# Attention, soft experts and a feed-forward on one core: the first chunk of the feed-forward ahead of the branch, its flag by GpSimd

### What is the reference?

```python
x = attention(q, k, v)                  # 4 x 8 heads, window 32, 32 global tokens
# soft mixture: 32 slots, 8 experts, N = 2176 tokens
logits = x @ phi
slot_out = experts(softmax(logits, 0).T @ x)
x = softmax(logits, 1) @ slot_out       # 2176 x 512
# feed-forward: 512 -> 2048 -> 512
h = x @ w_in
g = h - tanh(h)
out = g @ w_out
```

### What was edited?

All 16 steps of chunk 1 run ahead of the branch, which now stands between chunk 1 and chunk 2. The maxima of P are taken by VectorE from the high half of P in SBUF, one each behind steps 8 to 11, and the maximum over them behind step 12. GpSimd makes the flag from them by its all-partition maximum, behind its last low half. The transpose and the last maximum are gone. In the first main step the tiles are taken in the order 0, 1, 3, 2. The branch for large h begins chunk 1 anew, with its counters moved.

```diff
-        EARLY_H, EARLY_SQUARES, EARLY_G = 6, 5, 3
+        EARLY_H, EARLY_G, EARLY_USED, EARLY_OUT = NC + 3, NC, NC - 1, CHUNKS[0]
...
                 low_half(c)
+            pool.wait_ge(pmax_ready, 1)
+            nc.gpsimd.partition_all_reduce(pall[:, 0:1], pmax[:, 4:5], P, RMAX).then_inc(flag_ready, 1)
...
                 elif i == 1 and c == 6:
                     pe.wait_ge(P_halves_ready, 4)
-                    pe.wait_ge(flag_ready, 1)
                 else:
                     pe.wait_ge(g_ready, NC * i + c - 3 + done)
                 pe.matmul(cols(h_bank(i, c), width), Pst[:, P * c:P * c + P], c_cols(i, width),
...
+                for t in (0, 1, 3, 2) if c == 0 and i == 1 else range(tiles):
                     if c == 0:
                         pe.wait_ge(out_copied, tiles_before(i - 1) + t + 1)
                     if c == 0 and i == 1:
...
             def feed_forward(general):
-                for i in range(1, NCH + 1):
-                    chunk(i, CHUNKS[i - 1], CHUNKS[i] if i < NCH else 0, general,
-                          EARLY_G if i == 1 and not general else 0)
+                for i in range(1 if general else 2, NCH + 1):
+                    chunk(i, CHUNKS[i - 1], CHUNKS[i] if i < NCH else 0, general)
...
             spread(3)
-            for c in range(EARLY_G):
-                hidden(1, c + 3, 512)
-                main(1, c, 4, False)
-                if c == 1:
-                    pe.wait_ge(P_halves_ready, 4)
-                    pe.wait_ge(pmax_ready, 1)
-                    pe.transpose(cols(7, P)[0:1, :], pmax[:, 4:5], ident).then_inc(pmax_turned, 1)
+            chunk(1, CHUNKS[0], CHUNKS[1], False)
             pe.wait_ge(flag_ready, 1)
             big = pe.value_load(flag_bits)
             with pe.If(big < SMALL_BITS):
                 feed_forward(False)
             with pe.Else():
-                for t in range(4):
-                    pe.matmul(cols(t, 512), gg[2][:, P * t:P * t + P], wlo_first[:, 2, :], start=False, stop=True)
-                pe.wait_ge(square_ready, NC + EARLY_SQUARES)
-                pe.wait_ge(negtanh_ready, NC + EARLY_G)
                 for c in range(3):
                     hidden(1, c, 512, True)
                 feed_forward(True)
...
             act.wait_ge(slot_out_ready, 2)
             high_half(4)
-            for c in range(3, EARLY_SQUARES):
+            for c in range(3, NC):
                 squares(1, c, 512)
-                high_half(c + AHEAD)
-            def results(i, t):
-                act.wait_ge(out_ready, tiles_before(i) + t + 1)
+                if c + AHEAD < NC:
+                    high_half(c + AHEAD)
...
             act.wait_ge(flag_ready, 1)
             big = act.value_load(flag_bits)
             with act.If(big < SMALL_BITS):
-                chunk(1, 4, 0, EARLY_SQUARES)
                 with act.Fori(2, 4) as i:
                     chunk(i, 4, 4)
                 chunk(4, CHUNKS[3], 4)
                 chunk(5, CHUNKS[4], CHUNKS[3])
+                results(5, 0)
...
+            MAX_AT = (8, 9, 10, 11)
             def halves_P(n):
                 dve.wait_ge(P_high_ready, n + 1)
-                nc.vector.tensor_reduce(pmax[:, n:n + 1], cols(SPREAD_BANK[n], 512), AX.X, ALU.max,
-                                        apply_absolute_value=True).then_inc(pmax_parts_ready, 1)
-                if n == 3:
-                    dve.wait_ge(pmax_parts_ready, 4)
-                    nc.vector.tensor_reduce(pmax[:, 4:5], pmax[:, 0:4], AX.X, ALU.max).then_inc(pmax_ready, 1)
                 nc.vector.scalar_tensor_tensor(out=Pst[:, 512 * n:512 * n + 512],
                                                in0=Ph[:, 512 * n:512 * n + 512].bitcast(F32),
                                                scalar=cst[:, C_SELP:C_SELP + 1], in1=cols(SPREAD_BANK[n], 512),
                                                op0=ALU.mult, op1=ALU.add).then_inc(P_halves_ready, 1)
+            def max_P(n):
+                nc.vector.tensor_reduce(pmax[:, n:n + 1], Ph[:, 512 * n:512 * n + 512].bitcast(F32), AX.X, ALU.max,
+                                        apply_absolute_value=True).then_inc(pmax_parts_ready, 1)
...
             halves_P(3)
             times_h(1, 2, 512)
             difference(1, 2, 512)
-            dve.wait_ge(pmax_turned, 1)
-            nc.vector.tensor_reduce(pall[0:1, 0:1], cols(7, P)[0:1, :], AX.X, ALU.max).then_inc(flag_ready, 1)
+            times_h(1, 3, 512)
+            for c in range(3, NC):
+                if c + 1 < NC:
+                    times_h(1, c + 1, 512)
+                difference(1, c, 512)
+                if c in MAX_AT:
+                    max_P(MAX_AT.index(c))
+                elif c == MAX_AT[-1] + 1:
+                    dve.wait_ge(pmax_parts_ready, 4)
+                    nc.vector.tensor_reduce(pmax[:, 4:5], pmax[:, 0:4], AX.X, ALU.max).then_inc(pmax_ready, 1)
             dve.wait_ge(flag_ready, 1)
-            def chunk(i, tiles, after, first=0):
-                for c in range(first, NC):
...
             big = dve.value_load(flag_bits)
             with dve.If(big < SMALL_BITS):
-                times_h(1, EARLY_G, 512)
-                chunk(1, 4, 4, EARLY_G)
+                times_h(2, 0, 512)
                 chunk(2, 4, 4)
                 chunk(3, 4, CHUNKS[3])
                 chunk(4, CHUNKS[3], CHUNKS[4])
                 chunk(5, CHUNKS[4], 0)
+                last_result(False)
             with dve.Else():
```

More of the change, by code:

```diff
@@ L247, in program @@
             "so_copied", "soT_ready", "soT_copied", "P_parts_ready", "P_parts_copied", "P_ready", "P_high_ready", "P_halves_ready"))
-        pmax_parts_ready, pmax_ready, pmax_turned, flag_ready = (sem(n) for n in ("pmax_parts_ready", "pmax_ready", "pmax_turned", "flag_ready"))
+        pmax_parts_ready, pmax_ready, flag_ready = (sem(n) for n in ("pmax_parts_ready", "pmax_ready", "flag_ready"))
         w_high_first_ready, w_low_first_ready, last_copied = sem("w_high_first_ready"), sem("w_low_first_ready"), sem("last_copied")
@@ L780, in main @@
                 lo = wlo_first[:, c, :] if c < 4 else wlo[:, c, :]
-                for t in range(tiles):
+                for t in (0, 1, 3, 2) if c == 0 and i == 1 else range(tiles):
                     if c == 0:
@@ L795, in main, with chunk @@
                     mm.then_inc(g_used, 1)
-            def chunk(i, tiles, after, general, first=0):
-                for c in range(first, NC):
+            def chunk(i, tiles, after, general):
+                for c in range(NC):
                     if c + 3 < NC:
@@ L958, in _, with results, chunk @@
             high_half(4)
-            for c in range(3, EARLY_SQUARES):
+            for c in range(3, NC):
                 squares(1, c, 512)
-                high_half(c + AHEAD)
-            def results(i, t):
-                act.wait_ge(out_ready, tiles_before(i) + t + 1)
+                if c + AHEAD < NC:
+                    high_half(c + AHEAD)
+            def results(i, t, general=False):
+                act.wait_ge(out_ready, tiles_before(i) + t + 1 + (EARLY_OUT if general else 0))
                 act.wait_ge(out_stored[t], 16 * i)
                 nc.scalar.copy(oo[t][:], cols(t, 512)).then_inc(out_copied, 1)
-            def chunk(i, tiles, before, first=0):
-                for c in range(first, NC):
+            def chunk(i, tiles, before):
+                for c in range(NC):
                     squares(i, c, P * tiles)
-                    if not before and c + AHEAD < NC:
-                        high_half(c + AHEAD)
                     if c == 2:
@@ L978, in chunk_general @@
                 for t in range(before):
-                    results(i - 1, t)
+                    results(i - 1, t, True)
                 for c in range(NC):
@@ L994, in _ @@
                 chunk(5, CHUNKS[4], CHUNKS[3])
+                results(5, 0)
             with act.Else():
-                for c in range(EARLY_SQUARES + AHEAD, NC):
-                    high_half(c)
                 act.wait_ge(negtanh_ready, NC + EARLY_G)
@@ L1004, in _ @@
                 chunk_general(5, CHUNKS[4], CHUNKS[3])
-            results(5, 0)
+                results(5, 0, True)
         @block.vector
@@ L1217, in _, with chunk @@
             difference(1, 2, 512)
-            dve.wait_ge(pmax_turned, 1)
-            nc.vector.tensor_reduce(pall[0:1, 0:1], cols(7, P)[0:1, :], AX.X, ALU.max).then_inc(flag_ready, 1)
+            times_h(1, 3, 512)
[8 more added lines that the diff above has]
+                    nc.vector.tensor_reduce(pmax[:, 4:5], pmax[:, 0:4], AX.X, ALU.max).then_inc(pmax_ready, 1)
             dve.wait_ge(flag_ready, 1)
-            def chunk(i, tiles, after, first=0):
-                for c in range(first, NC):
+            def chunk(i, tiles, after):
+                for c in range(NC):
                     if c + 1 < NC:
@@ L1236, in chunk_general @@
                     at_step = DG * (NC * (i - 1) + c)
```

(19 more changed lines are left out.)

### What does the profiler show before the change?

The page is one execution under the profiler, slowest core; times in us unless marked ns, Lnnn a source line. Parts: engine busy times, 40 slices in busy tenths (PEclk is TensorE's granted clock), DMA queues, the critical chain, the costliest instruction groups (busy, mean ns, idle before and its releaser), DMA issues.

```text
span 325.5 us, 7775 instructions
## 1 busy us (share of the span) xinstructions
PE 312.6 (96%) x2969; PEld 221.5 (68%) x2969; DVE 208.2 (64%) x428; ACT 138.1 (42%) x290; POOL 64.0 (20%) x60
## 2 busy tenths in 40 slices
PE   7899999999999998999989999999999999999995
PEld 4476777777777784233432688888888888888884
DVE  3788988988988466411335876666666666566573
ACT  1366656766766441001216545252225222533531
POOL 0443443434434000000002986100000000000000
PEclk9999999999999999999999999999999999999999
DMA  7999999999997895799999400030003000300202
GB/s 224 379 370 335 325 372 410 375 381 395 373 405 263 322 401 198 304 359 424 410 387 386 181 0 2 0 130 0 2 0 129 2 0 0 130 3 0 97 2 73
DMA packets 19664, 69.56 MB, mean 214 GB/s; under 512 B 4016, under 2 KB 5552, under 8 KB 16048
## 3 DMA queue, kind: packets, MB, share of 16 engines
q1 hardware_dynamic: 19632, 69.14, 56.8%
HBM read 64.41 MB, written 4.46 MB: 212 GB/s over the span
## 4 chain that ended last, share of the span: by engine, by line
PE 85%; DVE 9%; issue 4%; ACT 1%; DVEq 1%
PE ps L791 18%; PE ps L788 18%; PE ps L515 7%; PE ps L560 5%; PE ps L765 5%; PE ps L690 4%; PE ps L718 4%; DVE sc L1039 3%; PE ps L552 3%; PE ps L531 3%; PE ps L571 2%; PE ps L506 2%; PE ps L525 2%; PE ps L623 2%; PE ps L546 2%
## 5 line engine op out<-in xcount | busy, mean ns | idle before, releaser
L791 PE MATMUL ps<-wlo,gg 128*128 128x512 f32 x204 | 80.5, 395 | 0.0
L788 PE MATMUL ps<-whi,gg 128*128 128x512 f32 x204 | 80.3, 394 | 0.0
L1194 DVE SCALAR_TENSOR_TENSOR nt<-uu,ps 128x512 f32<-128x512 f32 (+2 forms) x80 | 48.5, 607 | 49.4 <-ACT uu L943 48.4
L943 ACT ACTIVATE uu<-ps 128x512 f32<-128x512 f32 (+2 forms) x80 | 42.8, 536 | 84.8 <-PE ps L765 81.3
L425 POOL TENSOR_TENSOR sc<-sc,mx 128x640 f32<-128x640 f32 x32 | 40.1, 1253 | 62.7 <-DVE mx L1044 62.7
L1205 DVE TENSOR_TENSOR gg<-nt,ps 128x512 fp32r<-128x512 f32 (+2 forms) x80 | 48.0, 601 | 0.1
L788 PEld LDWEIGHTS ps<-whi,gg 128*128 128x128 f32 x204 | 38.4, 188 | 8.8
L791 PEld LDWEIGHTS ps<-wlo,gg 128*128 128x128 f32 x204 | 38.4, 188 | 8.0
L1039 DVE TENSOR_TENSOR sc<-ps,cst 128x640 f32<-128x640 f32 x32 | 26.2, 819 | 8.1 <-PE ps L515 7.9
L765 PE MATMUL ps<-cT,Pst 128*128 128x512 f32 (+2 forms) x80 | 29.0, 366 | 0.6 <-DVE gg L1205 0.5
L560 PEld LDWEIGHTS ps<-vv,eT 128*64 128x64 f32 x512 | 18.7, 137 | 13.4 <-issue 11.0
(11 more groups left out here) (115 smaller groups left out, 377.2 us busy)
## 6 DMA issues: line engine op xcount, KB each, us to landing
w<-moe_w SPq DMA_DIRECT2D x12, 2048.0 KB, 10.9
vv<-v_t SPq DMA_DIRECT2D x8, 1170.0 KB, 7.8
w<-moe_w SPq DMA_DIRECT2D x8, 1024.0 KB, 11.1
kT<-k_t SPq DMA_DIRECT2D x16, 416.0 KB, 6.4
out<-oo SPq DMA_DIRECT2D x17, 256.0 KB, 2.2
qT<-q_t SPq DMA_DIRECT2D x16, 256.0 KB, 7.7
win<-moe_w_in SPq DMA_DIRECT2D x4, 1024.0 KB, 15.8
wout<-moe_w_out SPq DMA_DIRECT2D x4, 1024.0 KB, 14.6
```

Of the source, the lines that this page charges most:

```text
L788: pe.matmul(o, g, hi, start=(c == 0), stop=False)
L791: mm = pe.matmul(o, g, lo, start=False, stop=(c == NC - 1))
L943: nc.scalar.activation(uu[c % 2][:, 0:width], cols(h_bank(i, c), width), ACT.Square, scale=(1.0 / 3) ** 0.5).then_inc(square_ready, 1)
L1194: nc.vector.scalar_tensor_tensor(out=nt[c % 2][:, 0:width], in0=uu[c % 2][:, 0:width], scalar=1.0, in1=cols(h_bank(i, c), width), op0=ALU. ...
```

### What were the times without the change?

| what | us |
|---|---|
| median of 3 runs | 328.35 |
| the profiled execution: its own time | 327.37 |
| its span, first to last instruction | 325.5 |
| TensorE busy | 312.6 (96%) |
| VectorE busy | 208.2 (64%) |
| ScalarE busy | 138.1 (42%) |
| GpSimd busy | 64.0 (20%) |
| granted TensorE clock, mean | 1.000 |
| one product by a high half (L788) | 0.395, 272 of them |
| VectorE: product L1194, sum L1205, mean | 0.607, 0.601 |
| ScalarE: square L943, mean | 0.536 |
| DMA engines busy, 168 to 186 us | 86% |
| DMA engines busy, 186 to 219 us | 9% |

### What happened to the run time?

The edit hardly moved the run time (-0.47%).

| | before | after |
|---|---|---|
| median, us (13 runs each) | 327.23 | 325.66 |
| the profiled execution: own time, span | 327.37, 325.5 | 325.23, 323.4 |
| chunk 1, from its first main product to that of chunk 2 | 35.28 | 33.47 |
| of it: first to fourth main step | 8.01 | 6.29 |
| fourth main step to chunk 2 | 27.27 | 27.18 |

After to before is 0.9953, with a 95% interval of 0.9931 to 0.9975: 1.6 us faster, where 329.2 us had been forecast. The 13 runs of before include the 3 known at the time of the prediction, whose median was 328.35.

The account below looks back on a forecast made before the run. TensorE was taken to bound the kernel from the feed-forward's first main step on. From 328.35 us: chunk 2 2.2 late, 1.7 gained, 0.5 lost on balance, plus 0.3 for the loop's entry, gave 329.2 us, range 326.5 to 331.8.

Parts of the forecast that it names:

- the 2.5 us that the prediction put on it: GpSimd's flag ahead of chunk 2: chunk 2 starts 2.2 us late, plus 0.3 for the loop's entry.
- The gain: First to fourth main step of chunk 1: maxima, transpose and wait leave TensorE's path, 1.7 us gained.
- a wait of 0.81 us: Wait behind the last maximum, before the fourth main step; counted within the 1.7 us gained.
- The maxima at steps 8 to 11: Chunk 1: a maximum fits in, as VectorE's product and sum take 0.6 to 0.7 us each of 2.10.
- The chain behind the flag: Between flag and chunk 2: branch 0.8 us, a square 0.6, two products and a sum 2.1.
- The load of GpSimd's other code: Behind GpSimd's last low half, from 202.6: about 8 us, making chunk 2 2.2 us late.
- The row of 10.05: GpSimd's standstill of 10.05 us on changing back to ordinary operations; at that cost chunk 2 starts 4.2 us late, 330.9 in all.
- The loop's entry behind the same flag: Ahead of chunk 2: the loop's entry now stands behind the flag too and costs 0.3 us.
- The two terms, 2.2 and 0.3: Ahead of chunk 2: its start 2.2 us late by the 8 us load, and 0.3 for the loop's entry.
- strongest other way: Ahead of chunk 2: load 6 us or less, flag by 209, branch hidden in a step's slack, 326.7 us.
- the estimate had been 327.1 us: Whole kernel, with the Trainium skill's load of 5.95 us ahead of the flag: about 327.1 us.

### Why was the prediction wrong?

The kernel became 1.6 us faster (ratio 0.9953, 0.9931 to 0.9975) because TensorE needs 6.29 us instead of 8.01 from the first to the fourth step of the feed-forward's first chunk: VectorE no longer takes maxima ahead of each half of P, and no engine stops at a branch there. The new way of making the flag costs 0.14 us, not the 2.5 us that the prediction put on it.

- The gain. The prediction had 1.7 us from four maxima, a transpose, a last maximum and a wait of 0.81 us. Measured: 35.28 us from the first main product to chunk 2 before, 33.47 after, 1.81 us. Right in size, and in mechanism but for one reading: it had all four maxima in that stretch and on the path, and two of them had ended by 176.1 us, ahead of its start at 178.85. It named no shares; with the maxima alone put back the first three steps took 7.33 us, and with the maxima alone taken out of the kernel before, 7.31, against 8.01 and 6.29. Each half of the change is worth 0.7 to 1.0 us, depending on whether the other is made; 0.27 us of the 8.01 comes of when the stretch began, and without it the 0.7 would be 0.4.
- The maxima at steps 8 to 11. They were to fit into VectorE's idle time, and did, with 0.2 us of a step to spare.
- The chain behind the flag. Branch, square, two products and a sum were put at 3.5 us. It took 3.55, and 3.56 in the run whose flag came later.
- The load of GpSimd's other code: the step that failed, a size and not a mechanism. The prediction had it begin at 202.6 (it began at 201.7, as the whole stretch lay 0.9 earlier in the trace) and last about 8 us, below the 10.05 seen behind the first all-partition maximum, for want of any row of a load in that direction. It lasted 5.95 us. Two microseconds less put the flag just in time: forecast was a chunk 2 that starts 2.2 us late, and it started 0.04 us late, with 0.10 more lost in its first step; with the flag made by a plain copy, 6.2 us earlier, neither shows. That the load would be shorter beside idle DMA engines was the right direction: with an ordinary operation put ahead of the first such maximum, beside 218 GB/s of traffic, it took 9.07 us (the first load of that code in the launch, so that not all of the difference need be the traffic). The row of 10.05 was a poor gauge on two counts: the traffic of that stretch (the DMA engines busy by 75%) is worth some 3 us, and the way back to ordinary code is about 1 us dearer than the way in (7.1 against 5.9, both with the DMA engines idle).
- The loop's entry behind the same flag was put at 0.3 us. ScalarE starts 0.85 us behind the flag, branch and entry together, about what the branch alone had been given; nothing shows of the 0.3.
- The two terms, 2.2 and 0.3, are 2.4 of the 2.5 us between the forecast of 0.9 us slower and the measured 1.6 us faster. The forecast was also counted from a median of 3 runs, 328.35, which 13 runs put at 327.23. That base is why even its strongest other way, put at 326.7 and so 1.65 us faster, lay above the 325.66 us that came of a gain of 1.6.
- The other side. The prediction's strongest other way, a load of 6 us or less whose cost hides in the slack of a step, is what happened. Its 326.7 us left out the 0.3 for the loop's entry. The Trainium skill, "GPSIMD Engine Reference", section 2.1 (Instruction dispatch), has 5.95 us for such a load. By that page the estimate had been 327.1 us, 1.25 below the time it was counted from. Here the traces agree where the DMA engines are idle (5.82 to 5.96 us in five runs), and the one beside traffic does not (9.07).

That there was no room to spare is shown too: with two subtractions of 1.3 us put ahead of the flag the stretch took 35.89 us, 2.42 more than the 33.47 of the changed kernel, and TensorE stood 2.30 us behind VectorE's sum. The load ended 0.04 us too late to cost nothing, and one of 8 us would have used up the gain, as an estimate from the two. That it came out so close was luck and not planned: the load had been put at 8 us. One thing stays open: that later flag cost 4.5 us in the medians (330.38 us against 325.91 with the flag made by a copy). The trace of one execution places 2.4 of it behind the flag and 1.5 ahead of the stretch, where the granted clock was 0.76 for 7 us; why it was lower in so many executions of that kernel isn't shown.

### What carries over to other kernels?

Before a custom operation is put on GpSimd, find out when GpSimd ran its last ordinary one, add the load, and then the chain from the result to the first operation that the bounding engine lacks; here 5.95 + 0.38 + 3.55 us came out 0.04 us too long. Take the load's price from a stretch with the same DMA traffic and the same direction, and when two prices are at hand, forecast by both ends rather than by their middle. Where two delays feed one wait, removing either alone can bring less than half of both (here 0.70 and 0.68 of 1.72 us): measure the four corners, and compare each step, as a part of such a difference can come of when the stretch began.

### What did the runs show of the hardware?

The change of configuration shows as 11 to 99 ns, and the time behind it as idle time "issue": 5.8 to 6.0 us into the all-partition maximum and 7.1 us out of it beside idle DMA engines, 9.1 us in at 218 GB/s (one trace), 10.0 us out at 293 GB/s.

Where a configuration is changed ahead of a wait, the load goes on during the wait: the first all-partition maximum started 0.14 us behind the end of its operand in the kernel before, 22.6 us after GpSimd's last ordinary operation.

When the load was put on the path at 127 us, TensorE had 0.79 us of work in 9, and its granted clock in that stretch fell from 1.0 to 0.81 on average; over the 7 us behind the pause it was 0.54, little above the lower of its two levels (1.2 of 2.4 GHz). The 32 products right behind it took 6.08 us, where they take 3.64 in the changed kernel. These 2.4 us and the 9.2 that VectorE waited for the maximum are 11.6 of the 12.2 us that this one run took more (337.87 against 325.66). In the pause of 2.3 us ahead of chunk 2, in the run with the later flag, the granted clock stayed at 1.00.
